# One spread matmul for both parts of an inverse, a reordered first batch, and weight casts moved within a step

### What does this kernel compute?

```python
kv = einsum('bhsd,bhse->bhde', k, v)          # 8 batches, 8 heads, 576 rows, 64 wide
out = einsum('bhsd,bhde->bhse', q, kv)
rms = sqrt(mean(out * out, axis=-1, keepdims=True) + 1e-6)
x = (out / rms * g_norm)                      # to (4608 tokens, 512)
x = (sigmoid(x @ w_gate) * (x @ w_val)) @ w_out      # 512 -> 1536 -> 512
h = x @ w_in                                          # 512 -> 2048
g = where(h <= -1, 0, where(h >= 1, h, (h + 1)**2 / 4))
return g @ w_out2                                     # 2048 -> 512
```

### What does the change do?

The root, the reciprocal and the high part are now computed on 48 rows, with the 16 values standing twice, in rows 0 to 15 and in rows 32 to 47; the low part is written over rows 32 to 47 of the high one. One matmul over the 48 rows then adds both parts. In the first batch the multiplies run by quarter, upper rows first, and the first operands wait for fewer of them. 16 warm passes ahead of the first spread become 3. GpSimd's waits for the second and third weight sets become waits for the first and second finished set. ScalarE's cast of set 1 goes behind the first four operand casts, and the casts of sets 2 to 5 go from the end of steps 0 to 3 to the head of steps 1 to 4.

```diff
-CONSTANTS = 6 + 2 * (P // D)
-WARM_START, WARM_COPY, WARM_ROOT = 10, 14, 16
+CONSTANTS = 7 + 2 * (P // D)
+PAIR = 32 + 2 * H
+WARM_START, WARM_COPY, WARM_ROOT = 10, 14, 3
@@ head_window
-            return slice(first, first + 16)
+            return slice(first, first + PAIR)
@@ GpSimd: the windows and the ones stand twice, 32 columns or rows apart
-                make(nc.gpsimd.memset(head_cols[rows, 16 + j:17 + j], 1.0 / D))
+                make(nc.gpsimd.memset(head_cols[rows, 16 + j:49 + j:32], 1.0 / D))
...
                 if task == 1:
-                    pool.wait_ge(inv_ready, 1)
+                    pool.wait_ge(v_ready, 1)
                 elif task == 2:
-                    pool.wait_ge(t_ready, SEVEN)
+                    pool.wait_ge(v_ready, 2)
@@ ScalarE
-                nc.scalar.copy(inv_hi[0:2 * H, :], inv[0:2 * H, :]).then_inc(inv_hi_done, 1)
+                nc.scalar.copy(inv_pair[0:PAIR, :], inv[0:PAIR, :]).then_inc(inv_hi_done, 1)
@@ split_item
-                        act.wait_ge(x_ready, 8 * (b + 1))
+                        act.wait_ge(x_ready, 8 * (b + 1) if b else 2)
...
+                if i == 3 and b == 0:
+                    act.wait_ge(x_ready, 6)
+                if i == 6 and b == 0:
+                    act.wait_ge(x_ready, 8)
@@ the opening
-            split_weights(1)
             for i in range(4):
                 split_item(0, i)
+            split_weights(1)
@@ step k, behind the first copy and the first sigmoid
+                if 1 <= k < 5:
+                    split_weights(1 + k)
@@ step k, at its end
-                if k < 4:
-                    split_weights(2 + k)
@@ VectorE
-                low(inv_lo[0:2 * H, :], inv[0:2 * H, :], inv_hi[0:2 * H, :]).then_inc(inv_ready, 1)
+                low(inv_pair[32:PAIR, :], inv[32:PAIR, :], inv_pair[32:PAIR, :]).then_inc(inv_ready, 1)
...
-            for c in range(K):
-                normalize(0, c)
+            normalize_part(0, 0, 0)
+            normalize_part(0, 1, 0)
+            normalize_part(0, 0, 1)
+            normalize_part(0, 1, 1)
+            split_item(0, 0)
             sum_item(0, 1)
-            split_item(0, 0)
+            normalize_part(0, 2, 0)
+            normalize_part(0, 3, 0)
             split_item(0, 1)
+            normalize_part(0, 2, 1)
+            normalize_part(0, 3, 1)
             sum_item(0, 2)
@@ TensorE, spread
-                    ones = spread_r[0:2 * H, N * h + P * c:N * h + P * (c + 1)]
-                    nc.tensor.matmul(banks[h][:, 0:C], ones, inv_lo[0:2 * H, :], start=True, stop=False)
-                    nc.tensor.matmul(banks[h][:, 0:C], ones, inv_hi[0:2 * H, :], start=False, stop=True).then_inc(spread_done, 1)
+                    ones = spread_r[0:PAIR, N * h + P * c:N * h + P * (c + 1)]
+                    nc.tensor.matmul(banks[h][:, 0:C], ones, inv_pair[0:PAIR, :], start=True, stop=True).then_inc(spread_done, 1)
```

More of the change, by code:

```diff
@@ L117, in program @@
         table_col = sb("table_col", [P, 1])
-        head_cols = sb("head_cols", [P, 32])
-        head_r = sb("head_r", [P, 32], f32r)
+        head_cols = sb("head_cols", [P, 64])
+        head_r = sb("head_r", [P, 64], f32r)
         V_BYTES, T_BYTES = CHUNKS * CHUNK * 4, T_SLOTS * 2 * C * 4
@@ L150, in program @@
         sq = place("sq", ATT2 + 9216, [P, S])
-        inv_hi = place("inv_hi", ATT2 + 11520, [P, C], f32r)
-        inv_lo = place("inv_lo", ATT2 + 12672, [P, C], f32r)
+        inv_pair = place("inv_pair", ATT2 + 11520, [P, C], f32r)
         t3_first = place("t3_first", ATT1 + 8192, [P, 2, C])
@@ L605, in _ @@
             for j, rows in enumerate(heads):
-                make(nc.gpsimd.memset(head_cols[rows, 16 + j:17 + j], 1.0 / D))
-                make(nc.gpsimd.memset(head_r[rows, 16 + j:17 + j].bitcast(f32), 1.0 / D))
+                make(nc.gpsimd.memset(head_cols[rows, 16 + j:49 + j:32], 1.0 / D))
+                make(nc.gpsimd.memset(head_r[rows, 16 + j:49 + j:32].bitcast(f32), 1.0 / D))
             make(nc.gpsimd.memset(eps_col[:], EPS))
-            ones = flat(kept[:])[0:2 * H, 0:2 * H * D]
+            ones = flat(kept[:])[0:PAIR, 0:2 * H * D]
             make(nc.gpsimd.memset(ones, 0.0))
             blocks = ones.rearrange("r (h d) -> r h d", h=2 * H)
-            make(nc.gpsimd.affine_select(out=blocks, in_=blocks, compare_op=ALU.not_equal, fill=1.0, base=0,
-                                         pattern=[[-1, 2 * H], [0, D]], channel_multiplier=1))
+            for first_row in (0, 32):
+                make(nc.gpsimd.affine_select(out=blocks, in_=blocks, compare_op=ALU.not_equal, fill=1.0, base=-first_row,
+                                             pattern=[[-1, 2 * H], [0, D]], channel_multiplier=1))
             pool.wait_ge(const_ready, CONSTANTS)
@@ L787, in root @@
                 reach(act, inv_ready, n)
-                nc.scalar.activation(inv[0:2 * H, :], M[0:2 * H, 0:C], ACT.Sqrt, bias=eps_col[0:2 * H, 0:1]).then_inc(rms_ready, 1)
+                nc.scalar.activation(inv[0:PAIR, :], M[0:PAIR, 0:C], ACT.Sqrt, bias=eps_col[0:PAIR, 0:1]).then_inc(rms_ready, 1)
             def split_inverse(n):
@@ L858, in _ @@
             act.wait_ge(const_ready, CONSTANTS)
-            nc.scalar.copy(spread_r[0:2 * H, :], flat(kept[:])[0:2 * H, 0:2 * H * D]).then_inc(spread_const, 1)
+            nc.scalar.copy(spread_r[0:PAIR, :], flat(kept[:])[0:PAIR, 0:2 * H * D]).then_inc(spread_const, 1)
             nc.scalar.activation(table_col[:], eps_col[:], ACT.Sqrt)
@@ L1117, in invert, with normalize_part @@
                 dve.wait_ge(rms_ready, n + 1)
-                nc.vector.reciprocal(inv[0:2 * H, :], inv[0:2 * H, :]).then_inc(inv_raw_ready, 1)
+                nc.vector.reciprocal(inv[0:PAIR, :], inv[0:PAIR, :]).then_inc(inv_raw_ready, 1)
             def split_inverse(n):
                 dve.wait_ge(inv_hi_done, n + 1)
-                low(inv_lo[0:2 * H, :], inv[0:2 * H, :], inv_hi[0:2 * H, :]).then_inc(inv_ready, 1)
+                low(inv_pair[32:PAIR, :], inv[32:PAIR, :], inv_pair[32:PAIR, :]).then_inc(inv_ready, 1)
+            def normalize_part(n, c, h):
+                dve.wait_ge(o_ready, K * n + c + 1)
+                dve.wait_ge(spread_done, 8 * n + 2 * c + h + 1)
+                part = xo[:, n % 2, c, cols(h)]
+                nc.vector.tensor_tensor(part, head_banks(n, c)[h][:, 0:C], part, ALU.mult).then_inc(x_ready, 1)
             def normalize(n, c):
-                banks = head_banks(n, c)
-                dve.wait_ge(o_ready, K * n + c + 1)
                 for h in range(2):
-                    dve.wait_ge(spread_done, 8 * n + 2 * c + h + 1)
-                    part = xo[:, n % 2, c, cols(h)]
-                    nc.vector.tensor_tensor(part, banks[h][:, 0:C], part, ALU.mult).then_inc(x_ready, 1)
+                    normalize_part(n, c, h)
             def sum_item(b, i):
@@ L1135, in sum_item @@
                     if b < B:
-                        dve.wait_ge(x_ready, 8 * (b + 1))
+                        dve.wait_ge(x_ready, 8 * (b + 1) if b else 4)
                     else:
@@ L1143, in sum_item @@
                     dve.wait_ge(t_ready, SEVEN * b + 2)
+                    if b == 0:
+                        dve.wait_ge(x_ready, 8)
                     done = sub(t_sum[:], b22, t_sum[:])
@@ L1576, in first_mean @@
                 for h in range(2):
-                    last = nc.tensor.matmul(M[0:2 * H, 0:C], head_cols[:, head_window(c, h)], squares[:, cols(h)],
+                    last = nc.tensor.matmul(M[0:PAIR, 0:C], head_cols[:, head_window(c, h)], squares[:, cols(h)],
                                             start=c == 0 and h == 0, stop=c == K - 1 and h == 1, skip_group_check=True)
@@ L1596, in mean_square @@
                     window = head_r[:, head_window(c, h)]
-                    nc.tensor.matmul(M[0:2 * H, 0:C], window, ps_lo[:, cols(h)], start=first, stop=False, skip_group_check=True)
-                    last = nc.tensor.matmul(M[0:2 * H, 0:C], window, ps_hi[:, cols(h)], start=False, stop=stop, skip_group_check=True)
+                    nc.tensor.matmul(M[0:PAIR, 0:C], window, ps_lo[:, cols(h)], start=first, stop=False, skip_group_check=True)
+                    last = nc.tensor.matmul(M[0:PAIR, 0:C], window, ps_hi[:, cols(h)], start=False, stop=stop, skip_group_check=True)
                 last.then_inc(ms_done, 1)
@@ L1608, in spread @@
                 elif banks is HB:
-                    pe.wait_ge(x_ready, 8 * n + 2 * c if n else 2)
+                    pe.wait_ge(x_ready, 8 * n + 2 * c if n else 3)
                 for h in range(2):
-                    ones = spread_r[0:2 * H, N * h + P * c:N * h + P * (c + 1)]
-                    nc.tensor.matmul(banks[h][:, 0:C], ones, inv_lo[0:2 * H, :], start=True, stop=False)
-                    nc.tensor.matmul(banks[h][:, 0:C], ones, inv_hi[0:2 * H, :], start=False, stop=True).then_inc(spread_done, 1)
```

(2 more changed lines are left out.)

### What did one profiled run look like?

One profiled execution on the slowest core, in us unless ns is written; L12 is line 12 of the kernel. 1 busy time (PEld: TensorE's weight loads), 2 busy tenths in 40 slices (PEclk: granted clock), 3 DMA queues, 4 the chain that ended last, 5 costly groups with the idle time before them and its releaser, 6 DMA issues. The chain is left out here.

```text
span 1717.6 us, 31915 instructions
## 1 busy us (share of the span) xinstructions
PE 1668.7 (97%) x12550; PEld 1630.0 (95%) x12552; DVE 1215.7 (71%) x1725; ACT 886.1 (52%) x1612; POOL 197.9 (12%) x265
## 2 busy tenths in 40 slices
PE   9899999999999999999999999999997899999999
PEld 6799999999989999999999999999997799999999
DVE  4577766777777765787778887777775576776664
ACT  4566666655555554444445555555553344444442
POOL 2510000014333221200002410000002100000000
PEclk9999999999999999999999999999998999999999
DMA  7444444334776779734534433333539944444450
GB/s 260 136 137 143 138 136 139 118 108 142 233 247 201 225 229 296 252 139 142 161 112 163 145 140 124 119 129 127 175 128 308 280 136 123 129 144 144 125 123 38
DMA packets 229317, 278.91 MB, mean 162 GB/s; under 512 B 33072, under 2 KB 172848, under 8 KB 229168
## 3 DMA queue, kind: packets, MB, share of 16 engines
q1 hardware_dynamic: 217104, 233.35, 41.5%
q0 software_dynamic: 12064, 43.52, 7.8%
HBM read 156.76 MB, written 120.06 MB: 161 GB/s over the span
## 5 line engine op out<-in xcount | busy, mean ns | idle before, releaser
L1524 PE MATMUL x<-t_hi,v_lo 128*128 128x288 f32 x1664 | 497.5, 299 | 25.0 <-ACT c_kept L1002 10.2
L1525 PE MATMUL x<-t_lo,v_hi 128*128 128x288 f32 x1664 | 491.8, 296 | 0.0
L1526 PE MATMUL x<-t_hi,v_hi 128*128 128x288 f32 x1664 | 490.3, 295 | 0.0
L1524 PEld LDWEIGHTS x<-t_hi,v_lo 128*128 128x128 f32 x1664 | 312.7, 188 | 31.8 <-ACT c_kept L1002 10.9
L1526 PEld LDWEIGHTS x<-t_hi,v_hi 128*128 128x128 f32 x1664 | 314.0, 189 | 0.0
L1525 PEld LDWEIGHTS x<-t_lo,v_hi 128*128 128x128 f32 x1664 | 313.3, 188 | 0.1
L1524 PE MATMUL y<-t_hi,v_lo 128*128 128x288 f32 x832 | 249.7, 300 | 7.7 <-DVE gate L1080 3.0
L1525 PE MATMUL y<-t_lo,v_hi 128*128 128x288 f32 x832 | 246.2, 296 | 0.0
L1526 PE MATMUL y<-t_hi,v_hi 128*128 128x288 f32 x832 | 245.8, 295 | 0.0
L1524 PEld LDWEIGHTS y<-t_hi,v_lo 128*128 128x128 f32 x832 | 156.6, 188 | 14.5 <-DVE gate L1080 5.1
L1524 PE MATMUL x<-v_hi,t_lo 128*128 128x256 f32 x576 | 163.8, 284 | 5.5 <-DMA v_lo<-fold_lo 2.9
(11 more groups left out here) (193 smaller groups left out, 3546.0 us busy)
## 6 DMA issues: line engine op xcount, KB each, us to landing
g_scratch<-c_tile SPq DMA_DIRECT2D x128, 288.0 KB, 2.4
gq<-g_scratch SPq DMA_DIRECT2D x64, 512.0 KB, 6.3
h_scratch<-gate SPq DMA_DIRECT2D x192, 144.0 KB, 2.5
hq<-h_scratch SPq DMA_DIRECT2D x32, 864.0 KB, 5.2
stage<-w_in POOLq DMA_DIRECT2D x68, 256.0 KB, 3.4
kv_ring<-kv_in SPq DMA_DIRECT2D x30, 512.0 KB, 4.5
fold_hi<-fold_hi SPq DMA_DIRECT2D x14, 896.0 KB, 6.6
fold_lo<-stage SPq DMA_DIRECT2D x14, 896.0 KB, 6.2
```

Of the source, the lines that this page charges most:

```text
L1524: nc.tensor.matmul(dst, s_lo, m_hi, start=start, stop=False, skip_group_check=True)
L1525: nc.tensor.matmul(dst, s_hi, m_lo, start=False, stop=False, skip_group_check=True)
L1526: return nc.tensor.matmul(dst, s_hi, m_hi, start=False, stop=stop, skip_group_check=True)
```

### How fast was the old version?

| | |
|---|---|
| three timed runs | 1717.74, 1723.49, 1727.33 us; median 1723.49 us |
| profiled execution, and its span | 1719.36 us, 1717.6 us |
| TensorE busy | 1668.7 us (97%) |
| VectorE, ScalarE, GpSimd busy | 1215.7, 886.1, 197.9 us |
| TensorE busy from 100 to 300 us | 200.00 of 200 us, granted clock 1.00 |
| TensorE busy from 40 to 45, 45 to 50 us | 2.49, 3.85 of 5 us, granted clock 1.00 |
| granted clock from 30 to 35 us | 0.67 |

### Faster or slower?

Change in run time: -0.96%.

The changed kernel takes 1706.64 us (median of 6 runs, 1705.35 to 1708.42), the kernel before 1723.99 us (6 runs, 1717.74 to 1727.33): a ratio of 0.9904, interval 0.9887 to 0.9921, or 17.35 us less. The profiled execution took 1706.1 us.

What follows compares the result with a forecast made beforehand. The prediction took TensorE to bound the first expert block and summed 8.3 (removed matmuls) - 1.0 (overlap) + 1.5 (opening) + 1.5 (casts) = 10.3 us, rounded to 11: 1712.5 us, range 1706 to 1719.

Steps and rivals of the forecast that it cites:

- The half that it had: Spread matmuls of the eight batches: 64 disappear at 0.13 us each, 8.3 us, of which 7.3 in the seven later batches.
- The wider rows: Root, reciprocal and split on more rows: they work on the same columns and cost nothing.
- an earlier first product: Opening: an earlier spread and a first product needing two of eight multiplies, held back by key-value matmuls, gain 1.5 us.
- the moved casts: Step 1: the weight cast follows the next copy and GpSimd starts sooner, 2 us, part given back; net 1.5 us.
- an overlap: First batch: its part of the removed spread matmuls overlaps the opening, so 1.0 us is taken off the sum.
- The spread: Opening: with three warm passes in front, the spread can start some 2.3 us earlier.
- that obstacle: Opening: the next batch's key-value matmuls, 2.98 us, stand between spread and first product and wait for their own load.
- the sign that the prediction gave: Step 1: the cast, now ahead of the second copy, gives back part of the 2 us gained.
- The forecast's rival: Opening at lower clock some 15 us more, four steps stalled 1.7 us each by casts: 1726 us; no separate chance given.
- That TensorE is busy: First expert block, 100 to 300 us: TensorE is busy throughout, so every matmul removed there should shorten the run.

### Why the prediction had the direction right and its sum too small

The prediction was 1712.5 us (1706 to 1719); the kernel took 1706.64, 17.35 us less than the 1723.99 of the kernel before, where 11 us were forecast. The terms of the forecast add up to 10.3 us, which it rounded to 11. That the time still lies inside the range, 0.64 us above its lower end, is luck: about half of the gain came from something that the forecast does not contain.

The main cause is in two parts of like size, and the prediction had one of them. The half that it had: on a busy TensorE, one matmul over 48 rows takes the place of two over 16, and 64 spread matmuls go away. It counted 0.13 us for each, 7.3 us in seven later batches. Measured, the six batches spread between steps 9 and 57 save 7.29 us, 1.0 to 1.2 us each, somewhat over the 1.04 counted. With this pairing alone on the kernel before, that stretch took 333.29 us against 340.32 before, and the whole kernel 1715.69 us against 1721.47. The wider rows cost nothing, as forecast: with the pairing alone the reciprocal took 1.94 us and the low part 0.45 us, as before.

The half that it missed, 8.45 us, came behind step 57 of the 96 steps of the first expert block, where no batch is spread and nothing on TensorE changed but the number of instructions ahead. TensorE's program arrives in blocks of 16 KB (they moved when nothing but TensorE instructions was added); the trace has two of them in the 33.6 us of six steps, so they keep their place against the steps. The section "Instruction fetch mechanics" of "Runtime: NRT & Kernel Launch" in the Trainium skill says that instructions come by a DMA queue in blocks of 16 KiB, 256 instructions each. The trace agrees on the size, with 99 packets and 1.62 MB on that queue. The section calls the cost of crossing such a boundary mostly hidden; here a block cost time by way of a load. In the kernel before, a block came within 0.44 us of every load of the next batch from scratch memory (1152 KB, one in six steps). Those loads took about 1.4 us to issue instead of 0.37 and 7.8 us to land at the median instead of 5.9. The stores of the folded weights, which ScalarE casts in this stretch, are queued behind these loads and landed later as well (median 6.2 us against 4.9). ScalarE's next cast waited for them (13.4 us in total, against 4.9), and TensorE waited for the copy behind the cast (6.9 us, against 2.5). Taking 154 instructions out moved the blocks away. Steps behind these loads hold 7.2 of the 8.45 us; the rest is in step 89, which took 8.20 us in the changed kernel and 9.40 to 9.82 us in the six others, with or without such meetings, and is not explained.

Two kernels show that it was the place of the instructions. With 102 more instructions of empty work on TensorE and no other edit, the kernel before went from 1721.47 to 1716.69 us and its steps 57 to 95 from 230.61 to 224.47 us. With 154 more, the changed kernel lost most of this gain: 228.88 us against 222.16 in these steps, and 1714.04 us against 1706.64 in all; a longer opening took 3.7 us in its profiled execution. In all seven profiled executions these steps took 228.40 to 232.88 us where seven or all eight loads met a block, 227.69 where four did, and 222.16 and 224.47 where none did.

The opening was counted as 1.5 us for an earlier first product and 1.5 us for the moved casts, less 1.0 for an overlap. The first product of the first expert block came 0.34 us earlier. The spread, which the forecast had 2.3 us earlier, came 0.58 us earlier, because the inverse was ready at 27.82 us instead of 25.83: the reciprocal ahead of it started 1.5 us later in this execution, and the low part took 0.99 us instead of 0.45. In a kernel with the new opening and the moved casts, but two spread matmuls as before, it took 1.00 us as well, and with the pairing alone 0.45. In the two long cases an addition of GpSimd, which the change lets start sooner, begins 0.03 to 0.04 us ahead of the low part and runs for 0.73 us beside it, and in the two short ones none does; whether that is the reason was not tested by itself. The first operand was still complete 2.9 us earlier, but the product stood behind the key-value matmuls, which waited 0.41 us for their own load. The forecast had named that obstacle and still allowed too much.

The casts did help, after a loss: ScalarE's copy that opens step 0 came 0.87 us late, because the cast of set 1 (1.68 us) now stands right ahead of it, and the copy of step 1 came 1.69 us early, a turn of 2.56 us. The next step gave 1.09 us back, the sign that the prediction gave for a cast ahead of the second copy. By the forecast, the two terms and the batch spread at step 3 should have saved 4.0 us up to step 9 (1.5 + 1.5 + 1.04). The changed kernel had saved 1.20 us there, while the opening and casts alone had saved 3.08 us in one execution. The granted clock may account for part of the difference: the changed kernel has 0.68 from 30 to 35 us, 0.84 from 35 to 40 and 0.80 from 40 to 45, the kernel before 0.67, 0.99 and 1.00. The forecast's rival, a clock at the lower level for 15 us after fewer warm passes, came in a short form: parts of two more stretches of 5 us, not 15 us. Whether the missing 13 passes brought it is open, since the opening alone, also with three passes, had 0.66 and then 1.00 again.

The step that failed is thus a tacit assumption: that behind the spread batches the two kernels run alike, because no line there was changed; the sum has no term for this stretch. That TensorE is busy was read from 100 to 300 us, where it holds, and was not read from 420 to 690 us, where ScalarE waited 13.4 us for stores and TensorE 6.9 us for ScalarE's copy.

What stays open: why a code block next to a load lengthens its issue to three or four times and delays its landing. Of the gain in steps 57 to 95, 6.1 us came with 102 more instructions on the kernel before, in one execution. In that execution step 90 was 1.0 us longer than before, and the granted clock was 0.91 from 640 to 680 us where the kernel before and the changed one have 0.96. With the 154 instructions put back, 6.7 us were lost in another execution: 3.2 of them behind the fifth to eighth load, 2.0 behind the third, 1.6 in step 89.

### What carries over to other kernels?

When a change gains or loses in a stretch that it does not touch, compare the stretch step by step and look at what else arrives there: a change in the number of instructions alone moved such a stretch of this kernel by 6.1 and 6.7 us. Where the loop of one engine fits a whole number of code blocks, as here two in six steps, a chance meeting of a block with an important load can repeat in every round, and empty instructions ahead of the loop test it; here 102 were enough and 36 were not. When a matmul is removed from a full engine, its spacing is a good price (0.13 us here; 48 of them saved 7.29 us, 0.15 each); the rest of a forecast should look for waits in every stretch, not only where the diff acts.

### What was not expected of the hardware?

- A load of 1152 KB with a code block of 16 KB beginning within 0.44 us of it took 0.64 to 1.85 us to issue, against 0.37 to 0.58 us without, in the kernel before, the changed one and the kernel before with 102 more instructions. The blocks next to these loads took 0.9 to 1.6 us themselves. In two other runs a block began 0.30 and 0.49 us behind the issue, and the issue stayed at 0.37 us; the second of these loads still took 8.36 us to land.
- The place of these blocks does not follow the count of instructions evenly: 102 more moved the blocks away from all eight loads. With 36 more, four of the eight loads still met a block; of the other four blocks three lay 1.1 to 1.4 us earlier and one 0.5 us later, where 2.4 us earlier had been worked out for all.
